# Attention and two MLPs on one core: Q and K turned as raw pairs of heads, scores of two heads on the array's row halves, weighing in two bursts

**Profile.** The page is one execution under the profiler, slowest core; times in us unless marked ns, Lnnn a source line. Parts: engine busy times, 40 slices in busy tenths (PEclk is TensorE's granted clock), DMA queues, the critical chain, the costliest instruction groups (busy, mean ns, idle before and its releaser), DMA issues.

```text
span 978.5 us, 19978 instructions
## 1 busy us (share of the span) xinstructions
PE 951.0 (97%) x6400; PEld 826.1 (84%) x6400; DVE 499.8 (51%) x1177; ACT 434.3 (44%) x826; POOL 496.4 (51%) x777
## 2 busy tenths in 40 slices
PE   5999999999999999999999999999999999999998
PEld 4777667776776679999999999999999888888886
DVE  5777787777877735423232322323243644444443
ACT  3767677766776644433232332333233522223321
POOL 6777777777777557633324333333375333333330
PEclk9999999999999999999999999999999999999999
DMA  5434344343442210101000000010024111111101
GB/s 140 106 99 115 109 126 132 91 114 95 139 117 73 74 42 1 50 1 44 7 25 25 25 24 24 24 46 24 0 90 127 36 55 44 43 43 50 47 22 33
DMA packets 62646, 60.67 MB, mean 62 GB/s; under 512 B 13328, under 2 KB 54288, under 8 KB 62608
## 3 DMA queue, kind: packets, MB, share of 16 engines
q1 hardware_dynamic: 51152, 46.02, 17.3%
q10 hardware_dynamic: 11456, 14.16, 4.3%
HBM read 36.18 MB, written 14.16 MB: 51 GB/s over the span
## 4 chain that ended last, share of the span: by engine, by line
PE 92%; issue 3%; DVE 2%; ACT 1%; DMA 0%; POOL 0%; ACTq 0%; DVEq 0%; SPq 0%; POOLq 0%
PE rows_ps L1164 20%; PE rows_ps L1118 10%; PE rows_ps L1220 10%; PE bank_d L1101 8%; PE turn_a L1081 6%; PE turn_a L1184 5%; PE turn_b L1184 5%; PE bank_d L1184 5%; PE bank_c L1184 5%; PE bank_d L1242 5%; PE bank_c L1242 5%; PE bank_c L1069 3%; DVE probs L665 1%; PE turn_b L1086 1%; PE turn_a L1230 1%
## 5 line engine op out<-in xcount | busy, mean ns | idle before, releaser
L431 POOL TENSOR_TENSOR act_l<-gate,act_h 128x288 fp32r<-128x288 f32 x128 | 103.1, 806 | 224.0 <-ACT act_h L944 224.0
L724 DVE TENSOR_TENSOR gate<-rows_ps,half_relu 128x288 f32<-128x288 f32 x128 | 58.7, 458 | 263.3 <-ACT half_relu L940 263.3
L1164 PE MATMUL rows_ps<-x_h,wi_h 128*128 128x288 f32 x512 | 151.7, 296 | 0.0
L1164 PE MATMUL rows_ps<-x_h,wi_l 128*128 128x288 f32 x512 | 151.2, 295 | 0.0
L1164 PE MATMUL rows_ps<-x_l,wi_h 128*128 128x288 f32 x512 | 150.5, 294 | 0.0
L665 DVE SCALAR_TENSOR_TENSOR probs<-rows_ps,thresh,probs 128x576 f32<-128x576 f32 x144 | 117.4, 815 | 47.5 <-ACT probs L853 45.8
L1118 PE MATMUL rows_ps<-k_t,q_t 128*128 128x288 f32 x640 | 124.8, 322 | 14.9 <-DVE probs L665 12.9
L1118 PEld LDWEIGHTS rows_ps<-k_t,q_t 128*128 128x128 f32 x640 | 91.8, 193 | 46.4 <-issue 29.4
L827 ACT ACTIVATE p_t<-turn_a 128x512 f32<-128x512 f32 x144 | 86.3, 599 | 97.3 <-PE turn_a L1081 96.0
L944 ACT ACTIVATE act_h<-gate 128x288 fp32r<-128x288 f32 x128 | 57.2, 447 | 154.0 <-PE bank_d L1184 89.9
L659 DVE TENSOR_REDUCE row_max<-rows_ps 128x1 f32<-128x576 f32 x144 | 108.5, 753 | 21.8 <-PE rows_ps L1118 21.5
(11 more groups left out here) (137 smaller groups left out, 2073.0 us busy)
## 6 DMA issues: line engine op xcount, KB each, us to landing
q_t<-q_t SPq DMA_DIRECT2D x30, 320.0 KB, 4.4
stage<-in_moe_w_in SPq DMA_DIRECT2D x24, 256.0 KB, 3.1
x_raw<-x_scratch SPq DMA_DIRECT2D x8, 576.0 KB, 4.0
x_scratch<-x_sb ACTq DMA_DIRECT2D x8, 576.0 KB, 3.2
q_raw<-in_q SPq DMA_DIRECT2D x16, 256.0 KB, 2.7
k_raw<-in_k SPq DMA_DIRECT2D x16, 256.0 KB, 2.7
v_raw<-in_v SPq DMA_DIRECT2D x16, 256.0 KB, 2.8
wo_raw<-in_moe_w_out SPq DMA_DIRECT2D x8, 512.0 KB, 4.3
```

Of the source, the lines that this page charges most:

```text
L431: pool.tensor_tensor(dst, src, rounded.bitcast(F32), ALU.subtract).then_inc(done, 1)
L1164: ins = pe.matmul(rows_ps[:, 0, m % 2, 0:CH], w[:, t, P * f:P * f + P], x[:, e, t, :], start=(i == 0), stop=(i == len(jobs) - 1))
```

**Old kernel.**

| what | value |
| --- | --- |
| median of 3 runs | 980.9 us (979.7 to 980.94) |
| profiled execution, its own time | 980.26 us |
| its span in the trace | 978.5 us |
| granted TensorE clock | 1.000 |
| busy in the stretch 100 to 356 us (256 us of attention) | PE 247.03, VectorE 192.94, ScalarE 174.95, GpSimd 181.31 us |
| VectorE, one tile | maximum 753 ns, mask 815 ns, copy of one block 287 ns |
| ScalarE, 512 columns of Q or K from PSUM | 690 ns with the scale, 598 ns without |
| ScalarE, 128 columns of Q or K from PSUM | 371 ns with the scale, 279 ns without |
| GpSimd | normalise 749 ns, threshold 267 ns, subtraction of 128 x 512 1274 ns |
| longest waits of TensorE in that stretch, in total | matmul for the mask 7.3 us, weight load for the mask 12.6 us |

**Computes.**

```python
# q, k, v: (4, 8, 576, 64) fp32; tau = 0.02
scores = scale * np.matmul(q, k.transpose(0, 1, 3, 2))
thresh = np.max(scores, axis=-1, keepdims=True) - tau
scores = np.where(scores >= thresh, scores, -1e9)
scores = scores - np.max(scores, axis=-1, keepdims=True)
attn = np.exp(scores)
attn = attn / (np.sum(attn, axis=-1, keepdims=True) + 1e-09)
x = np.matmul(attn, v)          # heads put side by side: (2304, 512)
h = x @ w_in                    # (512, 2048)
g = np.where(h >= 1, h, np.where(h <= -1, 0.0, (h + 1) ** 2 / 4))
x2 = g @ w_out                  # (2048, 512)
...                             # a second MLP with a softmax gate and a layer norm
```

**Patch.** Raw Q and K of both heads lie side by side and are transposed together, in one unit of Q, one of K and one of the remainders (three units for five); ScalarE copies each unit twice, rounded and raw, and GpSimd subtracts after the transposition. The swap by DMA is gone. The scores of a tile are summed from three products (rounded by rounded, remainder by rounded, rounded by remainder), each with 64 rows of the array for one head, the two heads alternating; the last tile uses all 128 rows. Tiles go in slots, four to a pair: three of two tiles and one of three. There are three row buffers (six of the eight PSUM banks); the two banks left hold, in turn, the transposed probabilities, the units of Q and K, and the sums of the weighing, which is done in two bursts per pair. ScalarE makes all copies of transposed probabilities, the remainder blocks of a slot in one. The core of the new code, in the order GpSimd, VectorE, ScalarE, TensorE:

```diff
+    UNITS = 3
+    Q_UNIT, REM_UNIT, K_UNIT = range(3)
+    SLOTS = 4
+    BODY_SLOTS = 2 * SLOTS
+    ROWS = 3
...
+        rows_ps = top.enter_context(nc.psum_tensor("rows_ps", [P, ROWS, 2, 512], F32))
         bank_c = top.enter_context(nc.psum_tensor("bank_c", [P, 512], F32))
         bank_d = top.enter_context(nc.psum_tensor("bank_d", [P, 512], F32))
-        qk_bank, x_bank = bank_c, bank_d
+        work_bank = [bank_c, bank_d]
+        turn_a, turn_b = rows_ps[:, 2, 0, :], rows_ps[:, 2, 1, :]
...
+            def qk_lo_part(d, e, u):
+                need(pool, raw_copied, 2 * UNITS, d, UNITS * e + u + 1)
+                at = (slice(None), slice(FULL * P, PW)) if u == REM_UNIT else \
+                    (0 if u == Q_UNIT else 1, slice(0, FULL * P))
+                lo(qk_t[(slice(None), e, 1) + at], turned_raw[(slice(None),) + at], qk_t[(slice(None), e, 0) + at], qk_lo)
...
+            def slot(d, s):
+                e, j = s // SLOTS + 1, s % SLOTS
+                for n in range(3):
+                    if n < len(tiles_of(s - 1)) and slot_lives(d, s - 1):
+                        normalise(d, tiles_of(s - 1)[n])
+                    if n < len(tiles_of(s)) and slot_lives(d, s):
+                        threshold(d, tiles_of(s)[n])
+                if not pair_lives(d, e):
+                    if s < 0:
+                        x0_part(j)
+                    return
+                if j == 0:
+                    w1_part(d, e, 0)
+                elif j == 1:
+                    w1_part(d, e, 1)
+                    w1_part(d, e, 2)
+                elif not (isinstance(d, int) and d == 0 and e == 0):
+                    if j == 2:
+                        qk_lo_part(d, e, Q_UNIT)
+                    else:
+                        qk_lo_part(d, e, REM_UNIT)
+                        qk_lo_part(d, e, K_UNIT)
...
+            def slot(d, s):
+                a, last = first_of(s), last_of(s)
+                if slot_lives(d, s - 1):
+                    mask(d, last_of(s - 1))
+                    sum_eps(d, s - 1)
+                    invert(d, s - 1)
+                if slot_lives(d, s):
+                    maximum(d, a)
+                    maximum(d, a + 1)
+                    mask(d, a)
+                    if last > a + 1:
+                        maximum(d, last)
+                        mask(d, a + 1)
...
+            def copy_unit(dst, u, bank):
+                if u == Q_UNIT:
+                    return act.activation(dst[:, 0, 0:FULL * P], bank[:, :], ACT.Copy, scale=q_scale[:, :])
+                if u == K_UNIT:
+                    return act.activation(dst[:, 1, 0:FULL * P], bank[:, :], ACT.Copy)
+                for h in range(2):
+                    rows, at = slice(D * h, D * h + D), FULL * P + REM * h
+                    act.activation(dst[rows, 0, at:at + REM], bank[rows, REM_COLS:REM_COLS + REM], ACT.Copy,
+                                   scale=q_scale[rows, :])
+                return act.activation(dst[:, 1, FULL * P:S], bank[:, REM_COLS + REM:REM_COLS + 2 * REM], ACT.Copy)
+            def unit_hi(d, e, u, bank):
+                need(act, qk_turned, 2 * UNITS, d, UNITS * e + u + 1)
+                need(act, scored, BODY, d, TILES * (e - 1))
+                copy_unit(qk_t[:, e, 0, :, :], u, bank).then_inc(qk_hi, 1)
+            def unit_raw(d, e, u, bank):
+                need(act, qk_lo, 2 * UNITS, d, UNITS * (e - 1) + u + 1)
+                copy_unit(turned_raw[:, :, :], u, bank).then_inc(raw_copied, 1)
...
+            def slot(d, s):
+                pair, j = s // SLOTS, s % SLOTS
+                u = s - 2
+                turns, here = slot_lives(d, u), slot_lives(d, s)
+                bank_1, bank_2, bank_3, bank_r = turn_banks(s)
+                later = pair_lives(d, pair + 1) and not (isinstance(d, int) and d == 0 and pair < 0)
+                sums = pair_lives(d, pair - 1)
+                if turns:
+                    copy_turned(d, first_of(u), bank_1)
+                if sums and j == 1:
+                    copy_x(d, pair - 1, 0, sums_bank(s - 1))
+                if later and j >= 2:
+                    unit = Q_UNIT if j == 2 else K_UNIT
+                    unit_hi(d, pair + 1, unit, unit_bank(s - 1, unit))
+                    unit_raw(d, pair + 1, unit, unit_bank(s - 1, unit))
+                if turns:
+                    copy_turned(d, first_of(u) + 1, bank_2)
+                    if j == 1:
+                        copy_turned(d, last_of(u), bank_3)
+                    if j in (0, 3):
+                        copy_rem(d, u, bank_r)
+                if here:
+                    exponential(d, first_of(s))
+                if turns and j in (1, 2):
+                    copy_rem(d, u, bank_r)
+                if later and j == 2:
+                    unit_hi(d, pair + 1, REM_UNIT, unit_bank(s, REM_UNIT))
+                    unit_raw(d, pair + 1, REM_UNIT, unit_bank(s, REM_UNIT))
+                if here:
+                    for m in tiles_of(s)[1:]:
+                        exponential(d, m)
+                if sums and j == 1:
+                    store_x(d, pair - 1, 0)
+                if sums and j == 3:
+                    copy_x(d, pair - 1, 1, sums_bank(s))
+                    store_x(d, pair - 1, 1)
...
+            def turn_unit(d, e, u, bank):
+                if u == Q_UNIT:
+                    need(pe, q_loaded[e], 48, d, 48)
+                if u == REM_UNIT:
+                    need(pe, q_loaded[e], 48, d, 48)
+                    need(pe, k_loaded[e], 48, d, 48)
+                    pe.sem_inc(waits_met, 1)
+                    for n, raw in enumerate((q_raw, k_raw)):
+                        at = REM_COLS + REM * n
+                        ins = pe.transpose(bank[:, at:at + REM], raw[0:REM, e, FULL, :, :].rearrange("p h d -> p (h d)"),
+                                           ident[0:REM, 0:REM])
                 else:
+                    raw = q_raw if u == Q_UNIT else k_raw
                     for t in range(FULL):
+                        ins = pe.transpose(bank[:, P * t:P * t + P], raw[:, e, t, :, :].rearrange("p h d -> p (h d)"),
+                                           ident[:, :])
+                ins.then_inc(qk_turned, 1)
...
+            def weigh(d, pair, g, bank):
+                end = SLOTS * pair + 2 * g + 1
+                need(pe, turns_copied, BODY, d, last_of(end) + 1)
+                need(pe, rem_copied, BODY_SLOTS, d, end + 1)
+                e = pair % 2
+                need(pe, v_loaded[e], 32, d, 32 * (pair // 2 + 1))
+                n = WIDE if g else 2 * P
+                for b in range(NB):
+                    for h in range(2):
+                        ins = pe.matmul(bank[D * h:D * (h + 1), 0:n], v_raw[:, e, h, b, :], p_t[g][:, h, b, :],
+                                        start=(b == 0), stop=(b == NB - 1))
+                ins.then_inc(x_summed, 1)
+            PARTS = ((0, 0), (1, 0), (0, 1))
+            def score_two(d, s):
+                e, m = s // SLOTS % 2, first_of(s)
+                need(pe, qk_lo, 2 * UNITS, d, UNITS * (s // SLOTS + 1))
+                need(pe, masked, BODY, d, m + 1 - ROWS + 1)
+                at = slice(P * (s % SLOTS), P * (s % SLOTS) + P)
+                for a in range(2):
+                    for i, (x, y) in enumerate(PARTS):
+                        for h in range(2):
+                            rows = slice(D * h, D * h + D)
+                            ins = pe.matmul(rows_ps[:, (m + h) % ROWS, a, 0:HS], qk_t[rows, e, x, 0, at],
+                                            qk_t[rows, e, y, 1, HS * a:HS * (a + 1)],
+                                            start=(i == 0), stop=(i == len(PARTS) - 1))
+                            if a == 1 and i == len(PARTS) - 1:
+                                ins.then_inc(scored, 1)
+            def score_last(d, s):
+                e, m = s // SLOTS % 2, last_of(s)
+                need(pe, masked, BODY, d, m - ROWS + 1)
+                for a in range(2):
+                    for i, (x, y) in enumerate(PARTS):
+                        ins = pe.matmul(rows_ps[:, m % ROWS, a, 0:HS], qk_t[:, e, x, 0, FULL * P:PW],
+                                        qk_t[:, e, y, 1, HS * a:HS * (a + 1)],
+                                        start=(i == 0), stop=(i == len(PARTS) - 1))
+                ins.then_inc(scored, 1)
...
+            def slot(d, s):
+                pair, j = s // SLOTS, s % SLOTS
+                u = s - 2
+                turns = slot_lives(d, u)
+                later = pair_lives(d, pair + 1) and not (isinstance(d, int) and d == 0 and pair < 0)
+                bank_1, bank_2, bank_3, bank_r = turn_banks(s)
+                a = first_of(u)
+                def first_turn():
+                    if turns:
+                        need(pe, rem_copied, BODY_SLOTS, d, u)
+                        if j == 3 and later:
```

(193 more changed lines are left out.)

350 lines of the change are left out of this document (73 added, 277 removed).

**Outcome.** The edit cost 9.0% of the run time.

The change makes the kernel slower: 1068.88 us (median of 4 runs, 1067.48 to 1071.82) against 980.92 us, a ratio of 1.0904 with a 95% interval of 1.0879 to 1.0929. The profiled execution took 1069.58 us, its span is 1067.7 us. All of it is in the attention: the first matmul of the first MLP starts at 435.89 us instead of 346.36 us (so the old attention ends some 10 us before the 356 us given for it above), and what follows takes 631.8 us after the change and 632.1 us before.

A forecast was written before the change was run, and what follows sets the result against it. TensorE bounded the attention before, at 20.4 us a pair; after, it waits for ScalarE: 23.5 us a pair, +45 to +50 us over 15 to 16 pairs, less perhaps 5 us at the start, giving 1018 us, range 972 to 1045.

The forecast's parts named there:

- the price of TensorE's work: Attention, TensorE: scores and transposes priced from the old profile, a run of four score matmuls at 0.64 us.
- 23.5 us a pair: Attention: forecast length of a pair after the change, from walking its four slots; 3 us more than before.
- the 2 to 2.5 us: Attention: forecast fall per pair in TensorE's own work, including about 1 us from halved transposes of Q and K.
- the shorter start: Start of the attention: no splits and no swap, perhaps 5 us less in all, an estimate.
- The forecast of 4.8 us of scores a pair: Attention, TensorE: 54 score matmuls, 48 able to overlap by row halves, 30 steps, some 4.8 us a pair.
- The four slots of a pair: Attention: TensorE's waits and work walked from scores to next scores: about 5.5, 4, 6 and 8 us.
- some 18 us a pair: Attention: ScalarE's exponentials, copies and sums after the change, against 13.9 us a pair before.
- The way to the other side: Attention: waits overlap better, ScalarE's chain under TensorE's shorter work; 18 to 18.5 us a pair, about 946 us; faster 0.2.

**Why the prediction was wrong.**

The prediction had the direction and the place right, and the size wrong: it gave 1018 us, and the kernel took 1068.88 us.

The main cause of the outcome: the change makes ScalarE copy each unit of Q and K (one of Q, one of K and one of their remainder rows for a pair of heads) twice, rounded and raw, out of two PSUM banks that also hold the transposed probabilities and the sums, and TensorE, whose next transposes and scores stand behind these copies in program order, waits for them. With the units of all pairs but the first left out, the changed kernel's attention ended 78 us earlier and the old kernel's 19 us earlier, so the units account for 59 of the 89 us lost. A good part of it is TensorE's clock: with 16 spare transposes put into the longest wait, and no wait taken away, the kernel took 1042.86 us, 26 us less.

The step that failed is the price of TensorE's work: the prediction took all of it at full clock, so that the fall of the clock behind the new waits stood in its sum at nothing. The waits themselves it had about right. Its 23.5 us a pair, less 17.4 to 17.9 us of TensorE's own work (19.89 us before, less the 2 to 2.5 us), leave 5.6 to 6.1 us for waits, by this estimate; measured were 6.01 us. With the clock kept up the kernel came to 1042.86 us, still 25 us above the forecast: the work saved was put 0.3 to 0.8 us a pair too high and the shorter start 2.4 us, together 7 to 15 us over 16 pairs (an estimate), and the rest is waits.

Point by point, with windows of one pair (length, busy time of TensorE and the other engines, granted clock, DMA), before, after, and after with the 16 spare transposes:

```profile
206.49:226.90 20.41, 19.89 (x146) 14.69 (x145) 16.25 (x46) 14.48 (x26) 15.75 (x30) 1.00 0.46 132
...
201.06:228.02 26.96, 20.95 (x150) 14.81 (x149) 15.61 (x35) 16.98 (x34) 13.94 (x24) 0.87 0.21 54
...
200.56:225.29 24.73, 20.11 (x167) 14.39 (x167) 15.53 (x35) 16.95 (x35) 13.92 (x24) 1.00 0.21 58
```

- TensorE's own work was to fall by 2 to 2.5 us a pair. It fell by less: 19.89 us busy in a pair before; with the clock kept up by spare transposes 20.11 us, of which these took 1.91, so 18.2 us of its own, 1.7 us less. The scores on row halves overlap: twelve take 0.99 us, two per 165 ns step, where four of the old ones took 0.64 us, 160 ns each. The forecast of 4.8 us of scores a pair, 30 such steps, came to 4.9 us (four times 0.99 and 0.90 for the last tile). The Trainium skill says that tiles of the array can load weights and multiply in parallel (TensorEngine Tiling (Array Packing), Key Properties); the trace agrees with these 0.99 us.
- The four slots of a pair were walked, each from its scores to the next ones, to about 5.5, 4, 6 and 8 us, 23.5 us in all. Measured: 5.95, 3.93, 7.04 and 10.04 us, 26.96 us. The first two are near; the last two were put 3.1 us too short. They hold the 1.88 us wait for the raw remainders and, from its end, 6.19 us at a granted clock of 0.50. The walk took every matmul at the clock of before, 1.00 over the whole span, while it added waits that the kernel before did not have.
- What the clock cost in that pair can be read twice: 5.87 us of work at half clock would be 2.9 us, and 20.95 us busy less the 18.2 us of own work leaves 2.7 us. So the 6.55 us that this pair lost are about -1.7 us of work, +2.7 us of clock and +5.5 us without work (6.01 us of 26.96 against 0.52 us of 20.41). With the spare transposes a pair got back less, 2.2 us, since other waits grew by about 0.5 us. The Trainium skill describes a kernel whose clock falls anew in every tile because TensorE waits for loads (TensorE: Matmul & The Clock Gate, HAM oscillation — how this bites in real kernels). The trace agrees as to the fall, with 0.50 in this pair, and in 15 of the 16 pairs the six score matmuls of the last tile took 1.30 to 1.81 us against 1.06 at full clock, but with copies in the place of loads, and its longest wait of 1.88 us is shorter than the 3 to 5 us of that kernel.
- ScalarE was put at some 18 us a pair. It was busy 16.98 us of 26.96, so it was not full; the copies cost by where they stand in its order, not by their sum. With each raw copy cut to one column the kernel took 1033.49 us, 35 us less, a part of it through the clock.
- A shorter start was put at 5 us; the first scores start at 10.12 instead of 12.76 us, 2.6 us sooner.
- The way to the other side, 18 to 18.5 us a pair, needed the waits to be hidden. Even with no units of Q and K after the first pair's a pair took 21.2 us.

Not foreseen was that part of the loss has nothing to do with Q and K: without units on both sides the new attention still ended 31 us later than the old one. With two banks left the new code weighs not in pieces spread over the tiles, but in bursts of 2.4 and 2.9 us in two adjacent slots, where VectorE waits for scores (2.3 us behind the first burst), while in each of the two others TensorE stands 1.4 us until a copy by ScalarE, and the mask that its scores need next ends only 0.16 and 0.06 us before they start. With one burst moved to the next slot the attention ended 15 us earlier, half of the 31; the rest was not taken apart.

**What to carry to other kernels.**

When two engines pass work through few buffers, walk the program order of both from buffer to buffer before adding up what either saves: here 1.7 us of work saved a pair stood against 5.5 us of waits, though no engine was full. Where a change brings waits to a TensorE that had hardly any, the work behind them may run at half clock, as here for 6.19 us of a pair: give that a price too. Spare matmuls in the gap tell that part from the wait itself, in one run. Work that can be spread to fill the other engine's turns is better not gathered in bursts side by side to save a buffer: moving one of two gave back 12 us here.

**What the runs showed of the hardware.**

Behind a wait of 1.88 us, with waits of 0.83 and 0.53 us ahead of it, the granted clock was 0.50 for 6.19 us, about a quarter of a pair's time. In the changed kernel without units the longest waits of a pair were 1.37 and 1.44 us, and the clock was 0.99 from 100 to 356 us. The longest wait alone does not decide: with the remainder blocks copied ahead of the exponential, waits of only 0.80 and 0.83 us, 0.66 us of transposes between them, were followed by a clock of 0.55 for 3.82 us.

In all three runs of the changed kernel without units (as such, with the copies reordered, and with the burst moved) TensorE also stood in the first MLP, whose code is the same, without any wait that the profile shows: 6.9, 6.4 and 7.3 us. The waits of TensorE from 420 us on, in the first of them (total us, times, longest):

```profile
PE rows_ps L1240 <- issue: 6.9, 4, 2.2
```

None of the other five kernels has this. The three moved 39 packets (0.64 MB) in queue q8, the one that the profile marks as instructions, the other five 21 or 22 packets (0.34 or 0.36 MB); code that is loaded again would fit both, but whether TensorE waited for it is not shown. In the run without units the MLP's clock was also lower, 0.98 from 500 to 700 us against 1.00 in the changed kernel. This late issue is why the attention's end, and not the total, was compared with the kernel before in these runs.
